# Padded loads of keys and queries, and chunk products moved from the front of a fused attention and expert kernel into its loop

## The diff under test

Keys and queries are padded on the host from 48 to 64 rows per group, so that one DMA over all 128 partitions takes the place of two over 48 (a pair of chunks is then twice 512 KB where it was twice 384 KB). Four `mix` and four `gram` products stay in front. `mix` 4 to 7 are made at loop steps 3 to 6, `gram` 4 and 5 at steps 8 and 10, and the rest one per chunk: `gram` 6 to 11 and `mix` 8 to 11 from the buffers `kT` and `qT` that the loop fills anyway, which are loaded once more for them. The sums of squares of the last three parts go to steps 12 to 14; the first expert's weights are requested earlier; and inside the loop the blocks of a pair are requested before the store of the inverse that precedes it rather than behind it. Cut to its core:

```diff
-BATCH_ENDS = [1, 3, PARTS]
+BATCH_ENDS = [1, 2, 3, PARTS]
...
+EARLY = 4
+AT_MIX = [None] * EARLY + [3, 4, 5, 6] + [AT_KS[c - 4] + 4 for c in range(8, NC)]
+AT_GRAM = [None] * EARLY + [8, 10] + [AT_KS[c - 4] + 2 for c in range(6, NC)]
+AT_PART = [None] * 3 + [12, 13, 14]
 AT_SPLIT = {4: (0, 0), 5: (0, 1), 7: (1, 0), 8: (1, 1)}
-AT_EMB = 10
+AT_SPLIT_END = 7
+AT_EMB = 18
...
-        kq = [keep(f"kq{i}", [P, 2 * NJ, D], at=w_at + i * part) for i in range(PARTS)]
-        qP = [keep(f"qP{i}", [P, GR, NJ, C], at=at) for i, at in enumerate((wl_at + 2 * part, w_at, w_at + pair))]
+        kq = [keep(f"kq{i}", [P, 2 * NJ, D], at=at) for i, at in
+              enumerate([w_at, w_at + part, w_at + 3 * part] + [x_at + (2 + i) * part for i in range(3)])]
+        assert part == 4 * 2 * KC * SLOT
...
+        qP = [keep(f"qP{i}", [P, GR, NJ, C], at=x_at + NC * (chunk_x - chunk_m) + 8 * chunk_m + i * pair) for i in range(2)]
...
+        sx = keep("sx", [P, BS, BS])
+        an.append(keep("an3", [P, NJ, C], at=top[0]))
+        sr = keep("sr", [P, BS, BS])
...
+        def a_buffer(c):
+
+            return c % NA if c < EARLY else NA
+
+        def a_stored(c):
+
+            return 16 * (c // NA + 1 if c < EARLY else c - EARLY + 1)
+
+        def mix_bank(c):
+
+            return psA if c >= 8 else psB if c in (1, 3) else psH
...
                 def load_pair(to, src, m, s):
-                    for g in range(2):
-                        sp.dma_start(to[g * C:g * C + D, :, :, :], src[GR * m:GR * (m + 1), g].rearrange("c d j t -> d c j t")).then_inc(s, 16)
+                    sp.dma_start(to[:, :, :, :], src[GR * m:GR * (m + 1)].rearrange("c p j t -> p c j t")).then_inc(s, 16)
...
-                load_parts(1)
                 load_pair(qP[0], qT, 0, s_qP[0])
                 load_pair(kP[1], kT, 1, s_kP[1])
-                load_parts(2)
-                sp.dma_start(cst[:, :], consts).then_inc(s_const, 16)
-                sp.dma_start(vns[:, :, :], vn[0]).then_inc(s_vn, 16)
+                load_parts(1)
                 for c in range(2):
                     store_a(c)
+                sp.dma_start(cst[:, :], consts).then_inc(s_const, 16)
                 load_blocks(0)
-                sp.wait_ge(s_red, 2)
+                sp.dma_start(vns[:, :, :], vn[0]).then_inc(s_vn, 16)
                 load_pair(qP[1], qT, 1, s_qP[1])
-                load_pair(kP[2], kT, 2, s_kP[2])
-                sp.wait_ge(s_red, 3)
-                load_pair(qP[2], qT, 2, s_qP[2])
-                for m in range(3, PARTS):
-                    load_parts(m)
+                load_first(0)
                 for c in range(2):
                     load_corner(c)
                 store_a(2)
+                sp.dma_start(kns[:, :, :], kn[0]).then_inc(s_kn, 16)
+                sp.dma_start(kTs[:, :, :], kT[1]).then_inc(s_kT, 16)
+                sp.dma_start(qTs[:, :, :], qT[1]).then_inc(s_qT, 16)
+                load_parts(2)
                 sp.dma_start(embs[0:E, :], emb).then_inc(emb_in, 16)
                 sp.dma_start(wgs[:, :, :], wg.rearrange("(k p) e -> p k e", p=P)).then_inc(s_wg, 16)
                 sp.dma_start(taus[:, :], tau.to_broadcast([P, 1])).then_inc(tau_in, 16)
-                for m in range(KP, PARTS):
-
-                    sp.wait_ge(m_done, GR * (m - KP + 1))
-                    if m == KP + 1:
-                        sp.wait_ge(g_done, 4)
-                    load_pair(kP[m % KP], kT, m, s_kP[m % KP])
-                    load_pair(qP[m % KP], qT, m, s_qP[m % KP])
-                sp.dma_start(kns[:, :, :], kn[0]).then_inc(s_kn, 16)
-                halves(kTs, kT, 1, s_kT)
-                halves(qTs, qT, 1, s_qT)
-                sp.wait_ge(m_done, GR * KP + 2)
-                load_pair(kP[0], kT, 2, s_kP[0])
                 store_inverse(0)
                 store_a(3)
                 for c in range(2):
                     load_inverse(c)
                 load_blocks(1)
-                sp.wait_ge(s_red, PARTS)
-                load_first(0)
+                load_pair(kP[2], kT, 2, s_kP[2])
+                sp.wait_ge(m_done, 2)
+                load_pair(qP[0], qT, 2, s_qP[0])
                 load_first(1)
-                sp.wait_ge(m_done, NC)
+                sp.wait_ge(vs_ready, 1)
+                sp.dma_start(vns[:, :, :], vn[1]).then_inc(s_vn, 16)
+                sp.wait_ge(m_done, 4)
+                sp.wait_ge(g_done, 4)
                 load_pair(kP[1], kT, 3, s_kP[1])
-                store_a(4)
-                store_a(5)
+                load_pair(qP[1], qT, 3, s_qP[1])
                 for s in range(LAST):
-                    if s + 6 < NC:
-                        store_a(s + 6)
-                    if s in (0, 2):
-                        m = 4 + s // 2
-                        sp.wait_ge(g_done, 2 * m - 2)
-                        load_pair(kP[m % 2], kT, m, s_kP[m % 2])
-                    if s == 6:
-                        load_blocks(2)
+                    if s - 2 in AT_GRAM[EARLY:6]:
+                        store_a(AT_GRAM.index(s - 2))
+                    if s - 2 in AT_GRAM[6:NC]:
+                        store_a(AT_GRAM.index(s - 2))
+                    if s == AT_GRAM[5] + 1:
+                        sp.wait_ge(g_done, 6)
+                        sp.wait_ge(m_done, 8)
+                        sp.wait_ge(y_done, 2)
+                        for m in range(3, PARTS):
+                            load_parts(m)
+                    if s >= 12 and s % 16 == 12 and s // 16 + 2 < NG:
...
                     if s - 1 in AT_SOLVED:
-                        n = AT_SOLVED.index(s - 1)
-                        store_inverse(n)
-                        if n + 2 < NG:
-                            load_blocks(n + 2)
+                        store_inverse(AT_SOLVED.index(s - 1))
                     if s - 1 in AT_KS[1:NC - 1]:
                         c = AT_KS.index(s - 1)
                         sp.wait_ge(ks_done, c)
-                        halves(kTs, kT, c + 1, s_kT)
+                        sp.dma_start(kTs[:, :, :], kT[c + 4 if 2 <= c <= 7 else c + 1]).then_inc(s_kT, 16)
+                    if s - 5 in AT_KS[2:8]:
+                        c = AT_KS.index(s - 5)
+                        sp.wait_ge(g_done, c + 5)
+                        if c >= 4:
+                            sp.wait_ge(m_done, c + 5)
+                            sp.dma_start(qTs[:, :, :], qT[c]).then_inc(s_qT, 16)
+                        sp.dma_start(kTs[:, :, :], kT[c + 1]).then_inc(s_kT, 16)
...
+                    if s in AT_MIX:
+                        copy_m(AT_MIX.index(s))
...
-                    if c >= NA:
-                        dve.wait_ge(an_out[c % NA], 16 * (c // NA))
-                    dve.tensor_tensor(an[c % NA][:, :, :], ps[:, :, :], over(gam[:, c, :], C), ALU.mult).then_inc(an_ready, 1)
+                    if c == NA:
+                        dve.wait_ge(an_out[0], 16)
+                    if c >= EARLY:
+                        dve.wait_ge(inv_out, 32 * (c // 2 - 1))
+                        if c > EARLY:
+                            dve.wait_ge(an_out[NA], a_stored(c - 1))
+                    dve.tensor_tensor(an[a_buffer(c)][:, :, :], ps[:, :, :], over(gam[:, c, :], C), ALU.mult).then_inc(an_ready, 1)
...
                 reduce_part(1)
-                reduce_part(2)
                 norms(1)
+                scale(2, psA)
                 dve.wait_ge(s_const, 16)
                 mask(0)
-                scale(2, psA)
                 solve(0, 0, BS - 1)
                 scale(3, psA)
-                for m in range(3, PARTS):
-                    reduce_part(m)
-                scale(4, psA)
-                scale(5, psH)
-                norms(2)
...
+                def mix(c):
                     m = c // GR
-                    i = m if m < 2 else m % 2
-                    pe.wait_ge(s_kP[i], 32 if m < 2 else 96 if m < 4 else 128)
-                    product(ps, kP[i][:, c % GR, :, :], kP[i][:, c % GR, :, :], D, C, C).then_inc(g_done, 1)
-
-                def mix(c):
-                    i, n = c // GR % KP, c // GR // KP
-                    pe.wait_ge(s_kP[i], 32 * (n + 1))
-                    pe.wait_ge(s_qP[i], 32 * (n + 1))
-                    if c >= 2:
-                        pe.wait_ge(mt_copied, c - 1)
-                    product(psB if c % 2 else psH, kP[i][:, c % GR, :, :], qP[i][:, c % GR, :, :], D, C, C).then_inc(m_done, 1)
+                    if c < 8:
+                        pe.wait_ge(s_kP[m if m < KP else 1], 16 if m < KP else 32)
+                        pe.wait_ge(s_qP[m % 2], 16 * (m // 2 + 1))
+                        keys, queries = kP[m if m < KP else 1][:, c % GR, :, :], qP[m % 2][:, c % GR, :, :]
+                    else:
+                        pe.wait_ge(s_kT, 16 * (2 * c - 9))
+                        pe.wait_ge(s_qT, 16 * (2 * c - 12))
+                        keys, queries = kTs, qTs
```

(125 more changed lines are left out.)

38 lines of the change are left out of this document (15 added, 23 removed).

## The computation

```python
# attention, one step per token; the kernel computes it in chunks of 64 tokens
k_n = k / (np.linalg.norm(k, axis=-1, keepdims=True) + 1e-06)
for t in range(S):
    kt, vt, bt = (k_n[:, :, t], v[:, :, t], beta[:, :, t, None])
    y[:, :, t] = np.einsum('bhd,bhde->bhe', q[:, :, t], state)
    v_old = np.einsum('bhde,bhd->bhe', state, kt)
    state = state + bt[:, :, :, None] * np.einsum('bhd,bhe->bhde', kt, vt - v_old)
...
# dense experts: every token through all 8, weighted by a balanced P
for e in range(E):
    h = np.maximum(x @ w1[e], 0.0)
    out += P[:, e:e + 1] * (h @ w2[e])
...
# routed experts: each token through the one that its logits pick
    h = np.maximum(x[mask] @ w1[e], 0.0)
    out[mask] = gate_w[mask, None] * (h @ w2[e])
```

## Where the time went without the edit

| what | before |
|---|---|
| median of three runs | 2467.56 us |
| profiled execution, its own time | 2474.41 us |
| its span | 2472.5 us |
| PE busy in the span | 2280.5 us (92%) |
| DVE, ACT busy | 1016.1 us (41%), 613.8 us (25%) |
| 0 to 30 us: PE busy, granted clock, DMA share | 15.34 us, 0.89, 0.88 |
| 30 to 60 us | 15.27 us, 0.65, 0.95 |
| 96 to 129 us | 8.39 us, 0.57, 0.85 |
| 129 to 192 us | 54.69 us, 0.58, 0.48 |
| 224 to 307 us (two chunks of the loop) | 67.04 us of 83, 0.89, 0.34 |
| 391 to 475 us (two more chunks) | 72.72 us of 84, 0.90, 0.35 |
| 700 to 1000 us (dense experts) | 300.00 us, 1.00, 0.05 |

### Its profile

How to read it: one execution, slowest core, us unless ns; L and a number is a source line. 1 busy time by engine, 2 the same in 40 slices (tenths; PEclk the granted TensorE clock), 3 DMA queues, 4 the chain that set the end, 5 groups by cost and what they waited for, 6 DMA issues and landing times.

```text
span 2472.5 us, 43060 instructions
## 1 busy us (share of the span) xinstructions
PE 2280.5 (92%) x18100; PEld 2117.9 (86%) x18100; DVE 1016.1 (41%) x1823; ACT 613.8 (25%) x1020; POOL 106.4 (4%) x106
## 2 busy tenths in 40 slices
PE   4477797889999999999999999999999997799998
PEld 4477797779899999899989989989999887799998
DVE  6145454442633333232332332333333324666664
ACT  2112222223211111111111111111111112466664
POOL 0000000000000000000000000000000000122221
PEclk7558898989999999999999999999999998799999
DMA  9954324332100000000000000000000001666661
GB/s 213 202 130 97 84 60 93 83 80 103 65 27 26 1 26 26 1 26 1 26 27 1 26 1 26 26 1 26 1 1 1 13 26 39 236 216 225 214 216 59
DMA packets 152994, 169.99 MB, mean 69 GB/s; under 512 B 82700, under 2 KB 113584, under 8 KB 152834
## 3 DMA queue, kind: packets, MB, share of 16 engines
q1 hardware_dynamic: 147970, 155.36, 21.9%
q0 software_dynamic: 4864, 12.20, 1.3%
HBM read 141.57 MB, written 28.71 MB: 69 GB/s over the span
## 4 chain that ended last, share of the span: by engine, by line
PE 85%; DVE 6%; SPq 4%; DMA 2%; issue 2%; ACT 1%; POOL 0%; POOLq 0%; DVEq 0%; ACTq 0%
PE psA L1427 20%; PE psH L1442 14%; PE psB L1427 8%; PE psB L1442 7%; PE psY L1442 7%; PE psY L1536 6%; PE psA L1523 3%; PE psB L1523 3%; PE psA L1235 3%; PE psH L1338 3%; PE psY L1353 3%; PE psH L1235 1%; DVE products L906 1%; PE psB L1311 1%; DVE sx L909 1%
## 5 line engine op out<-in xcount | busy, mean ns | idle before, releaser
L1427 PE MATMUL psA<-X,wh 128*128 128x512 f32 x1440 | 456.2, 398 | 5.8 <-DVE wl L1051 4.1
L1058 DVE SCALAR_TENSOR_TENSOR hl<-psA,hh 128x512 fp32r<-128x512 f32 x240 | 166.3, 693 | 647.8 <-ACT hh L736 647.7
L736 ACT ACTIVATE hh<-psA 128x512 fp32r<-128x512 f32 x240 | 144.0, 600 | 854.2 <-PE psA L1427 854.2
L1427 PEld LDWEIGHTS psA<-X,wh 128*128 128x128 f32 x1440 | 270.5, 191 | 52.8 <-issue 7.3
L1427 PE MATMUL psA<-X,wl 128*128 128x512 f32 x720 | 288.0, 400 | 0.0
L1442 PE MATMUL psH<-wh,hh 128*128 128x384 f32 x672 | 228.4, 340 | 0.0
L1442 PE MATMUL psH<-wh,hl 128*128 128x384 f32 x672 | 227.2, 338 | 0.0
L1442 PE MATMUL psH<-wl,hh 128*128 128x384 f32 x672 | 225.8, 336 | 0.0
L1058 DVE SCALAR_TENSOR_TENSOR hl<-psB,hh 128x512 fp32r<-128x512 f32 x96 | 66.6, 694 | 277.2 <-ACT hh L736 277.2
L1427 PE MATMUL psB<-X,wh 128*128 128x512 f32 x576 | 179.2, 392 | 0.0
L1182 DVE TENSOR_TENSOR vl<-vs,vh 128x768 fp32r<-128x768 f32 x152 | 145.1, 957 | 58.1 <-ACT vh L773 46.9
(11 more groups left out here) (233 smaller groups left out, 4301.7 us busy)
## 6 DMA issues: line engine op xcount, KB each, us to landing
vs<-v_d SPq DMA_DIRECT2D x38, 768.0 KB
vs<-v_d SPq DMA_DIRECT2D x19, 1536.0 KB, 12.2
ws<-w_d SPq DMA_DIRECT2D x28, 768.0 KB, 6.2
kP<-kT_d SPq DMA_DIRECT2D x20, 384.0 KB, 11.2
a_scratch<-an SPq DMA_DIRECT2D x12, 512.0 KB, 5.2
kq<-kn_d SPq DMA_DIRECT2D x6, 768.0 KB, 17.4
qP<-qT_d SPq DMA_DIRECT2D x12, 384.0 KB, 13.0
vn<-vn_d SPq DMA_DIRECT2D x12, 384.0 KB, 3.9
```

The source lines that it names most:

```text
L736: act.activation(hh[kk % 3][:, :], ps_h[kk % (2 if last else 3)], ACT.Relu).then_inc(hh_ready, 1)
L1058: dve.scalar_tensor_tensor(hl[b][:, :], ps_h[bank], 0.0, hh[b][:, :].bitcast(F32), ALU.max, ALU.subtract).then_inc(hl_ready, 1)
L1427: mm = pe.matmul(to, a[half][:, c, col], X[:, 2 * g:2 * g + 2, b, c, :], start=(n == 0), stop=(n == 3 * KC - 1))
```

## A guess before measuring

The prediction took the front to be bound by its transfers and their queue order. It summed -55 (front) + 25 (moved products) + 5 (waits) - 10 (wait for rs) to -35 to -40 us: 2429 us, range 2410 to 2453.

## Measured

Run time went down by 2.7%.

| | before | changed |
|---|---|---|
| median | 2467.57 us (4 runs, 2465.41 to 2472.86) | 2402.03 us (4 runs, 2396.96 to 2408.57) |
| ratio, 95% interval | | 0.9733 [0.9704, 0.9761] |
| span of the profiled execution | 2472.5 us | 2399.0 us |
| first product of the loop | 107.30 us | 60.72 us |
| first dense block in the loop (step 8) | 191.59 us | 105.12 us |

The change is faster by 65.5 us (2.7%). All of it is gained ahead of step 8 (191.59 - 105.12 = 86.5 us in the two profiled executions); the rest of the loop gives 13.1 back (444.6 us before, 457.8 after), and what follows it is unchanged. The two profiled executions thus lie 73.4 us apart, more than the medians do: each is a single execution of its kernel (2474.41 and 2400.81 us), and a landmark read from one can be several us off the typical one.

A forecast was written before the change was run, and what follows sets the result against it.

The forecast's parts named there:

- the 20 us wait for a pair of keys: TensorE, after starting the loop at 107.30 us, idles 20.28 us for a pair of keys, to 129.50.
- the eight copies that it put between solve and transpose: Front: first inverse solved at 58.4 us, but ScalarE transposes it only at 96.25, behind eight more copies of products.
- about 55 us less: Front: the expert's blocks begin near 134 to 140 us instead of 191.6.
- near 78 us: Expected time of the first loop product, with the transpose directly behind the solve.
- 134 to 140: Expected start in us of the expert's blocks, after steps 0 to 8 become about 7 us shorter than 62.
- adds bytes, a third more for each pair left: Front transfers: padding named as extra bytes, a third more per remaining pair; no separate time given.
- the forecast's whole of 35 to 40: Whole kernel: the summed forecast change, -35 to -40 us.
- The give-back: Full part of the loop: moved products cost 25 us, waits and late sums perhaps 5, shorter wait for rs wins 10.
- 25 us for twelve products: Full part of the loop: eight gram and four mix products, 64 matmuls taking 2.07 us each at high clock.
- 5 for new waits: Loop: perhaps 5 us for waits for psA and the reloaded buffers, and for VectorE's late sums.
- 10 won at the wait for the inverse: Loop: requesting next blocks ahead of the inverse's store shortens the wait for rs, 51.9 us in all, by 10.
- The strongest way to slower: Front bytes still delay steps 5 to 8, winning only 25 us; psA handovers stall chunks; about 2480 us; slower 0.04.

## Review

### Why the prediction was wrong

The kernel fell from 2467.6 to 2402.0 us. It was predicted at 2429 with a range of 2410 to 2453: right in direction, and 27 us too high. The main cause of the measured gain is a front that ends 86.5 us earlier (the loop's first dense block, at its step 8, at 105.1 us instead of 191.6), of which the loop gives 13 back. These are readings of two single executions, which lie 73 us apart; the medians lie 65.5 us apart.

- **Where the time sits was right.** The prediction said that the front is bound by transfers and by their order, that the transpose of the first inverse would come right behind the solve, and that the 20 us wait for a pair of keys would go. All three happened: the transpose at 51 us instead of 96, the loop's first product at 60.7 instead of 107.3. (Of the eight copies that it put between solve and transpose the trace of the kernel before has six, from 73.8 to 95.3 us; the sum does not use them.)
- **The failed step is "about 55 us less" for the front; it was 86.5.** With the new order but the old loads of 48 partitions it was 64.0 (step 8 at 127.6 us), and the wide loads took off another 22.5. Both of its terms were mis-sized. The loop's start was put "near 78 us", and came at 60.7; the steps from there to the first dense block were put at 56 to 62 us (78 to "134 to 140"), and took 44.4.
- **The start** had been given 20 us behind a solve that ends at 58.4 us. The kernel before had needed 11 from the transpose to the loop's first product (96.25 to 107.30 us); the changed kernel needed 9.7, and with the old loads 9.6, the loop starting at 66.7 us. So some 11 us of the miss (78 against 66.7) are, nearly all, waiting behind the solve that did not occur, and 6 are the loads. The prediction gives no working for the 20.
- **The steps** were sized well for the old loads, with which they took 60.9 us. With the wide ones they took 16.5 less, and the prediction had no term for that.
- **Padding was counted as a cost, and is a gain.** The prediction said that it "adds bytes, a third more for each pair left", as if the transfers ran at one rate. With padding as the only edit, the old kernel fell by 23.3 us; with the loads of the changed kernel put back to two of 48 partitions it rose by 22.1, and with two of 64 by 24.5. In the first 20 us a nearly full DMA moved 197 GB/s over 48 partitions, 235 over 64 and 335 over 128: a load over 48 partitions takes about as long as one over 64, and a pair of either is slower than one over all.
- **Of the 22 us that the loads are worth in the new order,** the traces show 6 in an earlier solve (loop start at 66.7 against 60.7 us) and 16 in the steps up to the first dense block (57.7 against 41.2 us, counted from the loop's second product). There TensorE's granted clock was 0.57 with the 48-partition loads and 0.82 with the 128-partition ones, and its busy time for the same 984 matmuls 47.8 and 35.0 us; the other 4 us are idle time that went. That the steps are shorter with the wide loads is shown: 52.1 to 57.7 us in four traces with narrow loads, 40.2 to 49.7 in nine with wide ones. That the loads raise the clock is not: loads over 64 partitions had 0.69, some kernels with wide loads 0.63 to 0.67, and in the old order, where padding was worth 23.3 us, the steps stayed at 58.5 us and 0.59. Why the clock rises stays open.
- **The order of work gave 42 to 43 us on its own,** more than the forecast's whole of 35 to 40.
- **The give-back was sized well.** Forecast were 25 us for twelve products, 5 for new waits and 10 won at the wait for the inverse, together 20 back; measured were 27.1 us of added busy time and 14 fewer of waits, together 13. (One execution of each is read here; the old loop took 433.3 us instead of 444.6 in the trace of the old order with padded loads, at a clock of 0.93 instead of 0.90, so the 13 can be some 10 off by the clock alone.) Repeating ten of the products cost 17.7 us, and repeating them once more 39.1, so 1.8 to 2.0 us each against the 2.07 assumed. The earlier request of the next blocks was worth 13.4 us by itself (with it put back the kernel took 2416.6 us against 2403.2, and waited 54.1 us for the inverse against 40.1; 10 us of it show in the loop behind step 8), where the prediction had 10.
- **The strongest way to slower did not occur:** steps 5 to 8 did not wait for the last pairs, and the handovers of the bank psA cost no more than one wait of 3.0 us.

### What to carry to other kernels

When a stage is bound by its transfers, read the rate beside the DMA share: 184 GB/s at a full share was not the ceiling but the shape of the loads, and one load over 128 partitions, carrying a third more bytes, beat two narrow ones (worth 22 to 23 us here). Work moved from a stalled front into a full loop costs its own length (1.8 to 2.0 us a product), so it pays only because the loop starts earlier by more. Where several loads share one queue, put those that nobody needs soon behind those that feed a wait, or issue them a step earlier: eight small loads between a store and the loads that wait for it cost 13.4 us.

### What the runs showed of the hardware

- TensorE stayed at its low level, 1.2 GHz (granted clock 0.50), for 44 us in which it was busy for 39.7, in the kernel with two more products in front, and was back at the high one within 20 us of the loop's start in the changed kernel (0.50 from 77 to 78 us, 1.00 from 80 to 84). Two products fewer in the steps bought nothing (2404.2 us against 2403.2).
- Six products of 64 matmuls whose results nobody reads, put into the idle time ahead of the loop, changed neither the clock behind it (0.82 with them and without) nor the time (2404.8 us against 2403.2).
- Executions of one and the same kernel spread with the clock: the four timed executions of the changed kernel took 2396.96, 2400.81, 2403.26 and 2408.57 us at mean granted clocks of 0.959, 0.958, 0.956 and 0.955.
- A DMA that carries a third more bytes over 64 partitions instead of 48 took about as long: the first product waited for its keys until 10.36 us with 64 and until 10.13 with 48, and until 7.67 with all 128 in one.
